# Half-height low-part matmuls for the 64 tail features, two steps on the two row halves of the array

### Which function is being tuned?

```python
def _attn_ref(x, weight_gen):
    ...
    w = np.exp(weight_gen - np.max(weight_gen, axis=-1, keepdims=True))
    w = w / (np.sum(w, axis=-1, keepdims=True) + 1e-09)
    ...
    out = np.einsum('bshk,bskhg->bshg', w, x_unf)      # taps k = 0..6
    return out.reshape(B, S, D)

def _moe_ref(x, w_in, w_out):
    h = x @ w_in                                       # 192 -> 2048
    g = np.where(h > 0.0, h, np.exp(np.minimum(h, 0.0)) - 1.0)
    return g @ w_out                                   # 2048 -> 192

def _moe2_ref(x, w_in, w_out):
    h = x @ w_in
    g = h * np.clip(h + 3.0, 0.0, 6.0) / 6.0
    return g @ w_out
```

### What does the change do?

The tail's low-part product of a step leaves `first_product` and becomes a matmul of 64 rows of `in_tail_lo` with the 64 high rows of the feed. Per group of four steps four of them are issued in a row, on the lower, the upper, the lower and the upper row half. They close the banks of the group's first two steps and open those of the other two. For the upper half the high rows are also written to `feed_again`, by one more ScalarE operation per feed. The lag of the second product becomes four steps and it is issued ahead of the first product; some ScalarE and VectorE operations change places at the start of a group. The part low by low of the tail, which the full height also added, is no longer computed.

```diff
--- before.py
+++ after.py
@@ -33,7 +33,7 @@
 AX_X = mybir.AxisListType.X
 
 P = 128
-LAG = 3
+LAG = 4
 RING = 4
 ATT_OPS = 20
 ATT_GEN = 2
@@ -62,7 +62,7 @@
     chunk_cols = chunk_steps * P
     pair = 2 * steps
     groups = tile_rows * heads
-    assert RING == LAG + 1
+    assert RING == LAG == chunk_steps
     assert tail == 64 and tiles * tile_rows == rows and steps % RING == 0 and d_ff == steps * P
     assert (seq // rows) * rows == seq and group * heads == d_model
 
@@ -112,8 +112,10 @@
         feed_hi = [sb(f"feed_hi{i}", [P, cols], F32R) for i in range(2)]
         feed_lo = [sb(f"feed_lo{i}", [P, cols], F32R) for i in range(2)]
         feed_tail = [sb(f"feed_tail{i}", [P, cols], F32R) for i in range(2)]
+        feed_again = [sb(f"feed_again{i}", [P, cols], F32R) for i in range(2)]
         y_raw = sb("y_raw", [P, cols])
-        y_low = sb("y_low", [tail, cols])
+        low_sums = sb("low_sums", [P, cols])
+        y_low, z_low = low_sums[0:tail, :], low_sums[tail:P, :]
         y_sum = sb("y_sum", [tail, cols])
 
         pre = sb("pre", [P, RING, cols])
@@ -122,7 +124,6 @@
         g_lo = sb("g_lo", [P, RING, cols], F32R)
 
         z_main = sb("z_main", [P, cols])
-        z_low = sb("z_low", [tail, cols])
         z_tail = sb("z_tail", [P, cols // 2])
         o_tile = sb("o_tile", [P, tile_rows, d_model])
 
@@ -286,19 +287,37 @@
                 w = slice(f * P, (f + 1) * P)
                 hi, lo, stacked = feed_hi[feed], feed_lo[feed], feed_tail[feed]
                 bank = h_bank[f % RING]
-                hi_done, lo_done, parts = (x_hi_ready, x_ready, 3) if layer == 0 else (y_hi_ready, y_ready, 2)
+                opened = f % RING >= 2
+                hi_done, lo_done, lo_parts, hi_parts = ((x_hi_ready, x_ready, 3, 4) if layer == 0
+                                                        else (y_hi_ready, y_ready, 2, 3))
                 if f == 0:
-                    pe.wait_ge(hi_done, parts * t + 1)
-                nc.tensor.matmul(bank[:, :], in_lo[:, layer, w], hi[:, :], start=True, stop=False)
+                    pe.wait_ge(hi_done, hi_parts * t + 1)
+                nc.tensor.matmul(bank[:, :], in_lo[:, layer, w], hi[:, :], start=not opened, stop=False)
                 nc.tensor.matmul(bank[:, :], in_hi[:, layer, w], hi[:, :], start=False, stop=False)
                 if f == 0:
-                    pe.wait_ge(lo_done, parts * t + 1)
+                    pe.wait_ge(lo_done, lo_parts * t + 1)
                 nc.tensor.matmul(bank[:, :], in_hi[:, layer, w], lo[:, :], start=False, stop=False)
                 if f == 0:
-                    pe.wait_ge(lo_done, parts * t + parts)
-                nc.tensor.matmul(bank[:, :], in_tail_hi[:, layer, w], stacked[:, :], start=False, stop=False)
-                nc.tensor.matmul(bank[:, :], in_tail_lo[:, layer, w], stacked[:, :], start=False, stop=True
-                                 ).then_inc(h_ready, 1)
+                    pe.wait_ge(lo_done, lo_parts * t + lo_parts)
+                mm = nc.tensor.matmul(bank[:, :], in_tail_hi[:, layer, w], stacked[:, :], start=False, stop=opened)
+                if opened:
+                    mm.then_inc(h_ready, 1)
+
+            def tail_products(b, f0, layer, feed, t):
+
+                if f0 == 0:
+                    hi_done, hi_parts = (x_hi_ready, 4) if layer == 0 else (y_hi_ready, 3)
+                    pe.wait_ge(hi_done, hi_parts * t + hi_parts)
+                if not (isinstance(b, int) and b == 0):
+                    pe.wait_ge(g_ready, b)
+                for f in range(f0, f0 + RING):
+                    half = slice((f % 2) * tail, (f % 2 + 1) * tail)
+                    moving = feed_again[feed] if f % 2 else feed_tail[feed]
+                    closes = f % RING < 2
+                    mm = nc.tensor.matmul(h_bank[f % RING][:, :], in_tail_lo[half, layer, f * P:(f + 1) * P], moving[half, :],
+                                          start=not closes, stop=closes)
+                    if closes:
+                        mm.then_inc(h_ready, 1)
 
             def second_product(q, f, layer, acc):
 
@@ -349,11 +368,13 @@
 
                     if isinstance(q, int) and q < steps and f % chunk_steps == 0:
                         pe.wait_ge(stage_lo, 4 * (f // chunk_steps + 1))
-                    first_product(f, layer, feed, t)
                     if f >= LAG:
                         second_product(q - LAG, f - LAG, layer, acc)
                     elif before is not None:
                         second_product(q - LAG, steps + f - LAG, *before)
+                    first_product(f, layer, feed, t)
+                    if f % RING == 1:
+                        tail_products(q - 1, f - 1, layer, feed, t)
                     if after is not None:
                         after(f)
 
@@ -426,6 +447,9 @@
                     act.wait_ge(x_turned, t + 1)
                 if part == 0:
                     src, dst = acc_main[acc][:, :], feed_hi[feed][:, :]
+                elif part == 3:
+                    act.wait_ge(x_hi_ready, 4 * t + 3)
+                    src, dst = feed_tail[feed][0:tail, :].bitcast(F32), feed_again[feed][tail:P, :]
                 else:
                     u = part - 1
                     src = acc_tail[acc][u * tail:(u + 1) * tail, 0:cols // 2].rearrange("p (c k) -> p c k", c=2)
@@ -447,15 +471,16 @@
 
             def round_y(t, feed, part):
                 act.wait_ge(y_summed, t + 1)
-                dst, src = [(feed_hi[feed][:, :], y_raw[:, :]), (feed_tail[feed][0:tail, :], y_sum[:, :])][part]
+                dst, src = [(feed_hi[feed][:, :], y_raw[:, :]), (feed_tail[feed][0:tail, :], y_sum[:, :]),
+                            (feed_again[feed][tail:P, :], y_sum[:, :])][part]
                 nc.scalar.activation(dst, src, ACT.Copy).then_inc(y_hi_ready, 1)
 
             def copy_z(phase_no, acc, part):
 
                 if part == 0:
                     act.wait_ge(acc_ready, phase_no)
-                src, dst = [(acc_tail[acc][tail:P, :], z_low), (acc_main[acc][:, :], z_main)][part]
-                nc.scalar.activation(dst[:, :], src, ACT.Copy).then_inc(z_copied, 1)
+                src, dst = [(acc_tail[acc][tail:P, :], z_low), (acc_main[acc][:, :], z_main[:, :])][part]
+                nc.scalar.activation(dst, src, ACT.Copy).then_inc(z_copied, 1)
 
             def copy_o(t, acc, part):
 
@@ -472,11 +497,14 @@
 
                 first = isinstance(q0, int) and q0 == 0
                 for f in range(steps):
+                    opens = f % RING == 0
+                    if opens and not (first and f == 0):
+                        round_g(q0 + f - 1, (f - 1) % steps)
                     if first:
                         negate_h(q0 + f, f)
                     else:
                         h_function(q0 + f, f, tile1)
-                    if not (first and f == 0):
+                    if not opens:
                         round_g(q0 + f - 1, (f - 1) % steps)
                     if first:
                         h_function(q0 + f, f, tile1)
@@ -487,7 +515,7 @@
             soften(0)
             for n in range(8):
                 cut_weight(n)
-            for part in range(3):
+            for part in range(4):
                 round_x(0, 0, 1, part)
 
             def during_first(f):
@@ -500,13 +528,15 @@
                     round_x(1, 0, 0, 1)
                 if f == 13:
                     round_x(1, 0, 0, 2)
+                if f == 14:
+                    round_x(1, 0, 0, 3)
 
             def during_second(f):
                 for n in cuts_at(steps + f):
                     cut_weight(n)
                 if 4 <= f < 6:
                     copy_y(1, 1, f - 4)
-                if 9 <= f < 11:
+                if 9 <= f < 12:
                     round_y(0, 1, f - 9)
 
             phase(0, 0, during_first)
@@ -524,10 +554,12 @@
                         round_x(t + 2, 0, 0, 1)
                     if f == 13:
                         round_x(t + 2, 0, 0, 2)
+                    if f == 14:
+                        round_x(t + 2, 0, 0, 3)
 
                 def during_l1(f):
-                    if 2 <= f < 4:
-                        round_y(t + 1, 1, f - 2)
+                    if 1 <= f < 4:
+                        round_y(t + 1, 1, f - 1)
                     if 4 <= f < 6:
                         copy_z(2 * t + 3, 1, f - 4)
                     if 8 <= f < 10:
@@ -647,7 +679,7 @@
 
             def cut_x(t, acc, feed, part):
 
-                dve.wait_ge(x_hi_ready, 3 * t + part + 1)
+                dve.wait_ge(x_hi_ready, 4 * t + part + 1)
                 if part == 0:
                     ins = nc.vector.tensor_tensor(feed_lo[feed][:, :], acc_main[acc][:, :],
                                                   feed_hi[feed][:, :].bitcast(F32), ALU.subtract)
@@ -665,7 +697,7 @@
                                         ).then_inc(y_summed, 1)
 
             def cut_y(t, feed, part):
```

(7 more changed lines are left out.)

### What did one profiled run look like?

One profiled execution on the slowest core, in us unless ns is written; L12 is line 12 of the kernel. 1 busy time (PEld: TensorE's weight loads), 2 busy tenths in 40 slices (PEclk: granted clock), 3 DMA queues, 4 the chain that ended last, 5 costly groups with the idle time before them and its releaser, 6 DMA issues.

```text
span 1277.0 us, 16553 instructions
## 1 busy us (share of the span) xinstructions
PE 1225.4 (96%) x5312; PEld 981.9 (77%) x5312; DVE 884.2 (69%) x1207; ACT 714.0 (56%) x1264; POOL 743.7 (58%) x546
## 2 busy tenths in 40 slices
PE   0899999999999999999999999999999999999998
PEld 0578787887878878787787878878787787878886
DVE  6858759576695866769577685866869577695442
ACT  2676565655555555565655655555564655656554
POOL 7786555555555555555555555555555555565554
PEclk9999999999999999999999999999999999999999
DMA  5230001000000000000000010000000000000000
GB/s 156 60 113 9 32 13 34 0 16 31 16 31 12 4 31 16 31 12 28 6 16 31 12 34 12 4 31 16 31 12 10 24 16 31 12 0 8 4 1 25
DMA packets 13870, 31.37 MB, mean 25 GB/s; under 512 B 1316, under 2 KB 7586, under 8 KB 13856
## 3 DMA queue, kind: packets, MB, share of 16 engines
q1 hardware_dynamic: 13856, 31.19, 7.5%
HBM read 24.89 MB, written 6.29 MB: 24 GB/s over the span
## 4 chain that ended last, share of the span: by engine, by line
POOL 46%; issue 36%; PE 14%; DVE 2%; POOLq 1%; DMA 1%; ACT 0%; SPq 0%; DVEq 0%
POOL g_lo L788 45%; PE acc_tail L315 1%; PE h L292 1%; PE h L299 1%; PE acc_main L317 1%; PE acc_main L316 1%; PE h L293 1%; PE h L296 1%; PE h L300 1%; PE acc_main L309 1%; PE acc_tail L310 1%; POOLq L787 1%; DVE tap L624 1%; DVE conv L604 1%; DMA x_tile<-in_x 1%
## 5 line engine op out<-in xcount | busy, mean ns | idle before, releaser
L788 POOL TENSOR_TENSOR g_lo<-g_full,g_hi 128x512 fp32r<-128x512 f32 x511 | 698.1, 1367 | 518.9 <-ACT g_hi L422 518.8
L422 ACT ACTIVATE g_hi<-g_full 128x512 fp32r<-128x512 f32 x512 | 322.2, 629 | 129.9 <-DVE g_full L644 119.6
L631 DVE TENSOR_SCALAR pre<-h 128x512 f32<-128x512 f32 x240 | 166.0, 692 | 256.7 <-PE h L300 256.6
L408 ACT ACTIVATE pre<-pre 128x512 f32<-128x512 f32 x240 | 151.9, 633 | 235.2 <-DVE pre L631 234.9
L411 ACT ACTIVATE pre<-h 128x512 f32<-128x512 f32 x256 | 152.0, 594 | 152.8 <-PE h L300 152.5
L644 DVE SCALAR_TENSOR_TENSOR g_full<-pre,h 128x512 f32<-128x512 f32 x256 | 172.8, 679 | 88.0 <-ACT pre L411 88.0
L315 PE MATMUL acc_tail<-g_lo,out_tail 128*128 128x512 f32 x512 | 206.3, 403 | 16.4 <-POOL g_lo L788 14.7
L292 PE MATMUL h<-feed_hi,in_lo 128*128 128x512 f32 x512 | 205.1, 401 | 0.8 <-ACT feed_hi L433 0.8
L299 PE MATMUL h<-feed_tail,in_tail_hi 128*128 128x512 f32 x512 | 202.9, 396 | 0.0
L293 PE MATMUL h<-feed_hi,in_hi 128*128 128x512 f32 x512 | 202.7, 396 | 0.0
L309 PE MATMUL acc_main<-g_hi,out_lo 128*128 128x512 f32 x512 | 202.4, 395 | 0.0
(11 more groups left out here) (69 smaller groups left out, 1097.4 us busy)
## 6 DMA issues: line engine op xcount, KB each, us to landing
x_tile<-in_x SPq DMA_DIRECT2D x14, 960.0 KB
result<-o_tile SPq DMA_DIRECT2D x16, 384.0 KB, 2.3
stage_out<-in_moe_w_out SPq DMA_DIRECT2D x8, 384.0 KB, 4.4
stage_in<-in_moe_w_in SPq DMA_DIRECT2D x8, 256.0 KB, 3.2
stage_tail<-in_moe_w_in SPq DMA_DIRECT2D x16, 128.0 KB, 3.7
gen<-in_weight_gen SPq DMA_DIRECT2D x16, 112.0 KB, 2.0
x_tile<-in_x SPq DMA_DIRECT2D x1, 768.0 KB
x_tile<-in_x SPq DMA_DIRECT2D x2, 283.5 KB
```

The lines of the kernel that those rows point to most:

```text
L422: nc.scalar.activation(g_hi[:, f % RING, :], g_full[:, f % RING, :], ACT.Copy).then_inc(hi_ready, 1)
L788: nc.gpsimd.tensor_tensor(g_lo[:, slot, :], g_full[:, slot, :], g_hi[:, slot, :].bitcast(F32), ALU.subtract).then_inc(lo_ready, 1)
```

### What were the times without the change?

| | |
|---|---|
| time, median of 3 runs | 1278.86 us (1278.55 to 1279.31) |
| profiled execution, span | 1277.0 us |
| TensorE busy | 1225.4 us, 96% |
| VectorE busy | 884.2 us, 69% |
| ScalarE busy | 714.0 us, 56% |
| GpSimd busy | 743.7 us, 58% |
| granted TensorE clock, mean | 0.999 |
| L300, tail low product, x512 | 202.2 us, mean 395 ns |
| L422, `g_hi`, x512 | mean 629 ns |
| L788, `g_lo`, x511 | mean 1367 ns |
| L631, L408, L640: clamp, Exp and `g_full` of layer one | mean 692, 633, 678 ns |
| L411, L644: Relu and `g_full` of layer two | mean 594, 679 ns |

### Faster or slower?

Slower: a run takes 1.7% more time than it did.

The changed kernel took 1301.43 us (1300.63 to 1301.95, 4 runs) beside 1279.05 us of the kernel before: 1.0173 times the time, 95% interval 1.0159 to 1.0188. The prediction was 1257 us, with 1286 as its upper end. The granted clock was 0.998 to 1.0 in the runs of both kernels, so nothing of this is the clock.

What follows compares the result with a forecast made beforehand. TensorE was taken to set the pace, its matmuls about 1,190 of 1278.86 us. From 1278.9 us, 39 gained on TensorE and 17 given back in waits gave 1257 us, range 1230 to 1286.

Steps and rivals of the forecast that it cites:

- The halves run side by side: In the tail products on TensorE: four half-height products take two places, saving 0.47 us per group, 60 us over 128 groups.
- The gain on TensorE: On TensorE, over 128 groups: 60 us from overlapping halves less 21 us for drains, 39 us gained.
- two drains: TensorE at changes of tiling mode: two per group would be 0.34 us, 43 us in all; half taken as likely.
- The waits in the convolving phases: Layer-two phases where VectorE also convolves: waits of 2.5 to 3 us per tile instead of 1.5, some 17 us over 14 tiles.
- The 1.3 us that it added for a Relu: Convolving layer-two phases: eighth g at 17.9 us, with its Relu 19.2 after h; TensorE arrives after 17.2 us.
- The layer-one phases, held to be free of waits: Layer-one phases: the chain from h to g_lo, about 4.2 us, fits into 20 places, 4.7 us.
- The rival that the prediction named: Whole kernel: halves overlap, drains cost 43 us in full, waits 3 us more per tile (42 us): 1304 us; slower 0.21.
- The 47.6 us of waits for GpSimd: TensorE before the change: 47.6 us of waits stand against GpSimd's low parts.

### Why was the prediction wrong?

**Main cause.** The block of four tail products makes TensorE wait for VectorE. It closes the first two banks of a group late and opens the other two early, and for the opening it needs the `g_full` of the whole group before. The wait stands ahead of all four products, the closing ones too; a block that closes first and waits then was not run. With the block taken out, at full height in every step and the new order kept, the kernel took 1273.7 us; with the block at full height 1294.5; with the block at half height, which is the change, 1301.4. The block costs 21 us, some 15 of them in the 14 convolving phases, those of layer two in which VectorE convolves (39.5 us each instead of 38.4), and its half height, in place of bringing some back, costs 7 more. With most of VectorE's convolution left out, the changed kernel took 1265.5 and the kernel before 1262.7 us: 19.5 us of the 22.4 go with that work of VectorE. The 2.9 that stay are a balance, of what the half height gains and what is lost outside the convolving phases.

**The halves run side by side.** Right. Both of a pair start together, and further pairs follow 0.23 us apart. This is what the Trainium skill says in TensorEngine Tiling (Array Packing), Tiling Modes: tiles work in parallel; the trace agrees.

**The gain on TensorE, put at 39 us.** This is the step that failed most: 8 us were gained. It took 0.47 us per group for the overlap, and half of 0.34 us for two drains, the pauses of TensorE at a change of height. Measured, a change of height costs 0.20 us, 0.10 before the first matmul of the new height and 0.10 after it, where the record of that matmul is 0.50 us long instead of 0.39. Two changes make 0.41 us and leave 0.06. In the layer-two phase of the last but one tile, where nothing waits, the change gained 0.25 us in four groups: 8 us in 128 groups. Halving the cost of the drains was the guess that had no row behind it; paid in full, the term would have been 60 - 43 = 17 us. That a change of height drains TensorE is on the same page of the Trainium skill, Tiling Modes; the first 0.10 us agrees with it. The second 0.10 us is a weight load that was not hidden: in the trace the weights of a matmul are loaded 0.23 us ahead of it, during the one before, but at both changes of height the load starts with the matmul itself (621.67 and 622.33 us), and the next load starts 0.11 us later. Why it isn't loaded ahead, the runs do not show.

**The waits in the convolving phases, put at 17 us.** Right in place and near in size. The prediction counted 2.5 to 3 us of waits per phase instead of 1.5. Against the same phases without most of the convolution they are 2.6 us (40.24 less 37.61) instead of 1.2 (39.07 less 37.85), so 14 x 1.4 = 20 us. The prediction followed the second to the eighth `g_full` through 17.9 us of VectorE's work and set TensorE's arrival 2 us ahead of that `g_full`'s end; the block after step 9 (counted from 0) then waited 1.5 us per phase. The 1.3 us that it added for a Relu fit two of them at 0.59 us, not one. It missed a second wait of 0.66 us, at the block after step 5. In the changed kernel one softmax product of VectorE took 1.45 us instead of 0.39, and it started 0.10 us behind a `g_lo` of GpSimd; with the block at full height it started ahead of that `g_lo` and took 0.39 us, and this wait was absent. All in all these phases grew by 1.17 us, 16.4 us over 14 of them, with the 0.25 us of the half height already taken off.

**The layer-one phases, held to be free of waits.** Wrong, and not priced at all. The chain from h to `g_lo` did fit. But h now comes later, while VectorE sums the output tail behind the h of step 6, and TensorE transposes that sum after step 7. It stood 0.55 us there in each phase, where it had not stood before. With the sum moved one step forward the kernel took 1294.2 us, 7.2 less. The new order, in which h is complete only at the end of a step, makes 0.20 of the 0.55 us: that much stayed with the block taken out. With the block at full height it was 0.44.

**The sum.** Gained 8 us, not 39; lost about 20 in the convolving phases (16.4 + 14 x 0.25), about 8 before the output transposes, and some 3 in the first two phases, which were 1.3 and 1.5 us longer: 23 us slower by this count, 22.4 measured. The rival that the prediction named, both drains in full and more waits, at 1304 us, is close to what happened, in part by luck: it had 43 us for the changes of height, which measured 0.41 x 128 = 52, and 42 us of waits, all in the convolving phases, where some 31 came in three places. The 47.6 us of waits for GpSimd that it names at its start add the weight load's and the matmul's record of the same stands (32.9 and 14.7); its sum did not use them.

**What stays open.** Why the order and lag alone made the kernel 5.6 us faster than before is only in part taken apart. The gain lies in the convolving phases (38.4 us instead of 39.1), and there a stand of 0.54 us for a `g_lo` of GpSimd, one in each of them before, is gone; which part of the new order removes it was not tried. The 3 us of the first two phases are the block's too, since with the block taken out they took 46.4 and 37.2 us (47.8 and 38.7 in the changed kernel, 46.5 and 37.2 before); which of its waits makes them was not tried.

### What carries over to other kernels?

Before two half-height matmuls are packed side by side, count the changes of height that they bring: at 512 columns two changes cost as much as nearly two full matmuls, so two pairs just broke even here (0.06 us gained), and each further pair of a run took 0.23 us, the time of one full matmul in place of two. When products are bunched so that they change height less often, ask which banks the bunch needs free and which results it delays; here that cost 21 us where the half height could bring 8. And an order that gains on one engine has to be checked at every place where another engine's work hangs on the old order, such as a sum in front of a transpose.

### What did the runs show of the hardware?

- Two matmuls of 64 rows on the two row halves, into two PSUM banks, started together and took one place: 0.23 us per pair at 512 columns, in a run of four pairs.
- A change between 128 and 64 rows cost 0.20 us at 512 columns, 0.10 on either side of the first matmul of the new height, whichever way the height changed. The weights of that matmul were loaded from its own start on, where others were loaded 0.23 us ahead.
- A product of 128 x 224 elements on VectorE took 1.45 us instead of 0.39 when it started 0.10 us behind a GpSimd operation of 1.30 us, and it ended 0.25 us after it, in all 14 rounds of the loop. The Trainium skill, GPSIMD Engine Reference, Specifications, lists GpSimd's SBUF interfaces as shared with VectorE when VectorE has two SBUF inputs, as this product has; the trace agrees.
